# Windowed attention feeding four experts: normalizing outputs instead of probabilities, with a new order of steps

### What is the reference?

```python
# q, k, v: (4, 8, 576, 64); w1: (4, 512, 1024); w2: (4, 1024, 512)
def _attn_ref(q, k, v):
    scores = scale * np.matmul(q, k.transpose(0, 1, 3, 2))
    mask = (rel >= 0) & (rel < 128)              # rel = query position - key position
    scores = np.where(mask, scores + bias[None], -1000000000.0)
    attn = np.exp(scores - np.max(scores, axis=-1, keepdims=True))
    attn = attn / (np.sum(attn, axis=-1, keepdims=True) + 1e-09)
    return np.matmul(attn, v)

x = attn_out.transpose(0, 2, 1, 3).reshape(2304, 512)
p = domain_probs / (domain_probs.sum(-1, keepdims=True) + 1e-09)
for e in range(4):
    out += p[:, e:e + 1] * (np.maximum(x @ w1[e], 0.0) @ w2[e])
```

### What was edited?

- The probabilities are no longer multiplied by the reciprocals of their sums (five VectorE multiplications per head, in place). The exponents go to the transposes as they are. The reciprocals of a head are stored to DRAM, loaded back as a row repeated over 64 partitions, and VectorE multiplies the head's outputs with them as it takes them out of PSUM (before, ScalarE copied them out).
- The split of the transposed probabilities has one buffer instead of two; the product with the values comes one step earlier (two steps behind the exponents, not three).
- In the steps with pieces of rounds, GpSimd and not ScalarE makes the high part of the values; GpSimd and not VectorE makes the low part of the first expert's weights.
- Each round of the three beside the heads takes 8 steps, with 2 or 3 pieces in a step.
- A head's scores may be read into the buffer of probabilities only when the transposes of the head two before are all done (before, the first bank's scores waited for the first half of them).
- All loops are written out; the rounds by themselves are otherwise the same.

```diff
+HOOKS = [(None, H[0], H[1]), (H[2], H[3], None), (H[4], H[5], None), (H[6], H[7], None),
+         (Y[0][0], Y[0][1], Y[0][2]), (Y[1][0], Y[1][1], None), (Y[1][2], Y[2][0], None),
+         (Y[2][1], Y[2][2], None)]
...
+            def store_inv(n):
+                slot = n % INV_SLOTS
+                sp.wait_ge(inv_done, n + 1)
+                sp.dma_start(inv_dram[slot:slot + 1, :].rearrange("a (u p) -> p (a u)", p=P),
+                             inv[n % 2][:, :]).then_inc(inv_out[slot], 16)
+            def load_inv(n):
+                slot, half = n % INV_SLOTS, n % 2
+                sp.wait_ge(inv_out[slot], (n // INV_SLOTS + 1) * 16)
+                need(sp, x_done[0], n - 1)
+                need(sp, x_done[1], n - 1)
+                sp.dma_start(inv_bc[half * DH:(half + 1) * DH, :],
+                             inv_dram[slot:slot + 1, 0:SEQ].to_broadcast([DH, SEQ])).then_inc(inv_in[half], 16)
...
             # GpSimd
+            for j in range(STEPS):
+                if live(j - 2):
+                    v_split(j - 2)
+                if live(j + 2):
+                    q_low(j + 2)
+                    k_low(j + 2)
+                for c in FIRST_CHUNKS.get(j, ()):
+                    weights_lo(c)
...
             # VectorE
-                    for u in range(UNITS):
-                        row = probs[pp][0:ROWS[u], PCOL[u]:PCOL[u + 1]]
-                        dve.tensor_scalar(row, row, inv[0:ROWS[u], u:u + 1], None, ALU.mult)\
-                           .then_inc(probs_done[u], 1)
...
+            def add_bias(n, b):
...
+                dve.wait_ge(scores_ready[b], n + 1)
+                need(dve, pt_ready[1], n - 1)
...
+            def outputs(n):
+                b, h = divmod(n, HEADS)
+                half = n % 2
+                rows = slice(half * DH, (half + 1) * DH)
+                dve.wait_ge(inv_in[half], (n // 2 + 1) * 16)
+                for lot, (_, q0, q1) in enumerate(LOTS):
+                    dve.wait_ge(o_ready[lot], n + 1)
+                    dve.tensor_tensor(x_kt[rows, h // 2, b * SEQ + q0:b * SEQ + q1],
+                                      o_bank[lot][0:DH, O_COL[lot]:O_COL[lot] + q1 - q0], inv_bc[rows, q0:q1],
+                                      ALU.mult).then_inc(x_done[lot], 1)
...
+            for j in range(STEPS):
+                if live(j):
+                    add_bias(j, 2)
+                    negate_max(j)
+                if live(j + 2):
+                    make_k_hi(j + 2)
+                if live(j - 3):
+                    outputs(j - 3)
+                if live(j - 2):
+                    transposed_lo(j - 2)
+                hook(j - 1, 2, piece)
+                if live(j - 1):
+                    reciprocals(j - 1)
...
+                hook(j, 0, piece)
+                if live(j + 1):
+                    add_bias(j + 1, 0)
+                    add_bias(j + 1, 1)
+                hook(j, 1, piece)
...
             # TensorE
+            for j in range(STEPS):
+                if live(j + 1):
+                    scores(j + 1, 0)
+                    scores(j + 1, 1)
+                hook(j, 0, piece)
+                if live(j - 2):
+                    attend(j - 2, 0)
...
+                    attend(j - 2, 1)
+                if live(j + 1):
...
+                    scores(j + 1, 2)
+                hook(j, 1, piece)
+                if live(j - 1):
+                    transposes(j - 1)
+                hook(j, 2, piece)
```

More of the change, by code:

```diff
@@ L77 @@
 PTCOLS = 2 * BANKC
+ALONE = HEADS + 3
+STEPS = NHEAD + 3
+BESIDE = (STEPS - ALONE) // HEADS
 PARTS = [range(0, 3), range(3, 6), range(6, FT)]
[L82 to L94, removed]
+H = [("h", _f, 0) for _f in range(FT)]
+Y = [[("y", _t, _i) for _i in range(len(PARTS))] for _t in range(TILES)]
+HOOKS = [(None, H[0], H[1]), (H[2], H[3], None), (H[4], H[5], None), (H[6], H[7], None),
+         (Y[0][0], Y[0][1], Y[0][2]), (Y[1][0], Y[1][1], None), (Y[1][2], Y[2][0], None),
+         (Y[2][1], Y[2][2], None)]
+UNITS_A_ROUND = FT + TILES
+FIRST_CHUNKS = {}
+_c = 0
+for _j, _n in enumerate([0, 1, 2, 1, 2, 1, 2, 1, 2, 2, 2, 4, 4, 4, 4]):
+    FIRST_CHUNKS[_j] = range(_c, _c + _n)
+    _c += _n
+assert _c == 2 * CHUNKS
+INV_SLOTS = 4
+S2_ALONE = ALONE - 2
 def attention_experts(nc, qk, va, vb, dp, w1, w2, out):
@@ L173, in attention_experts @@
         bias_in = [sem(f"bias_in{i}") for i in range(2)]
+        inv_in = [sem(f"inv_in{i}") for i in range(2)]
+        inv_out = [sem(f"inv_out{i}") for i in range(INV_SLOTS)]
         v_zeroed = sem("v_zeroed")
@@ L212, in need @@
         def need(eng, s, value):
-            if not isinstance(value, int) or value > 0:
+            if value > 0:
                 eng.wait_ge(s, value)
[L217 to L249, removed]
+        def live(n):
+            return 0 <= n < NHEAD
@@ new lines, in hook, with chunk_of, tile_chunks, chunk_place @@
+        def hook(j, n, piece):
+            if ALONE <= j < STEPS:
+                r, at = divmod(j - ALONE, HEADS)
+                if HOOKS[at][n]:
+                    piece(r, *HOOKS[at][n])
+        def chunk_of(e, which, c):
+            return (2 * e + (which == "w2")) * CHUNKS + c
+        def tile_chunks(e, which, f):
+            at = chunk_of(e, which, f * PER_TILE)
+            return range(at, at + PER_TILE)
+        def chunk_place(c):
+            m, at = divmod(c, CHUNKS)
+            return m // 2, m % 2, slice(at * CHUNK, (at + 1) * CHUNK)
@@ L251, in group_cols @@
         def group_cols(g):
-            a, c = g // PAIR_ROUNDS, (g % PAIR_ROUNDS) * GROUP
-            return x_cut[:, bass.ds(a, 1), :, bass.ds(c, GROUP)].rearrange("p a k c -> p (a k) c")
+            return x_kt[:, :, g * GROUP:(g + 1) * GROUP]
         def tiled(xg):
             return xg[:, :].rearrange("p (k c) -> p k c", k=KT)
[L259 to L265, removed]
@@ L288, in attention_experts, with heads_of, refilled @@
[L288 to L295, removed]
+        def heads_of(g):
+            return (((g + 1) * GROUP - 1) // SEQ + 1) * HEADS
+        def refilled(r):
+            e, g = divmod(r, GROUPS)
+            if g == GROUPS - 1 and e < NEXP - 1:
+                return e + 1, "w1"
+            if g == 0:
+                return e, "w2"
+            return None
@@ new lines, in load_bias, with load_chunk @@
+            def load_bias(n):
+                need(sp, scores_read[2], n - 1)
+                at = (n % HEADS) * SPAN
+                sp.dma_start(bias[n % 2][:, :], bias_dram[:, at:at + SPAN]).then_inc(bias_in[n % 2], 16)
+            def load_chunk(c):
+                s = c % STAGES
+                need(sp, stage_free[s], c // STAGES)
+                e, two, cols = chunk_place(c)
+                src = (w2 if two else w1)[e:e + 1, :, cols]
+                sp.dma_start(stage[s][:, :], src.rearrange("a p c -> (a p) c")).then_inc(stage_in[s], 16)
@@ L334, in _ @@
+            load_qk(0)
+            load_qk(1)
+            for c in range(STAGES):
+                load_chunk(c)
             sp.wait_ge(v_zeroed, 3)
-            load_v(0, 0)
+            load_v(0)
             sp.dma_start(share[:, :], dp).then_inc(dp_in, 16)
-            load_qk(2, 0)
-            load_qk(3, 1)
-            load_v(1, 1)
+            load_qk(2)
+            load_qk(3)
+            load_v(1)
             sp.wait_ge(bias_made, HEADS)
             sp.dma_start(bias_dram, bias_all[:, :]).then_inc(bias_kept, 16)
[L343 to L356, removed]
-                if js + 3 > LAST_TURN and live(js + 3):
-                    load_qk(j + 3, js + 3)
-                if hook:
-                    hook(0)
-                    hook(1)
-                if js - 1 > V_LAST_TURN and live(js - 1):
-                    load_v(j - 1, js - 1)
-                if hook:
-                    hook(2)
@@ L367, in piece @@
-            def piece(r, kind, n, part):
-                if r == 0 and kind == "h":
-                    for c in tile_chunks(n):
-                        if c + STAGES < CHUNKS:
-                            load_chunk(0, "w2", c + STAGES)
-            for j in range(4):
-                step(j, j)
-            turns = (LAST_TURN - 4) // 2
-            with sp.Fori(2, turns) as i:
-                step(i * 2, 4)
-                step(i * 2 + 1, 5)
-            for j in range(2 * turns, ALONE):
-                step(j, j)
@@ L381, in _ @@
-            for c in range(STAGES):
-                load_chunk(0, "w2", c)
-            shared(step, piece)
-            def load_w(e, which):
-                for c in range(CHUNKS):
-                    load_chunk(e, which, c)
-            load_w(1, "w1")
-            with sp.Fori(1, NEXP - 1) as e:
-                load_w(e, "w2")
-                load_w(e + 1, "w1")
-            load_w(NEXP - 1, "w2")
-            base = (NEXP - 1) * ROUNDS
-            with sp.Fori(0, ROUNDS) as g:
+            sp.wait_ge(bias_kept, 16)
@@ new lines, in _ @@
```

(288 more changed lines are left out.)

447 lines of the change are left out of this document (99 added, 348 removed).

### What did one profiled run look like?

One profiled execution on the slowest core, in us unless ns is written; L12 is line 12 of the kernel. 1 busy time (PEld: TensorE's weight loads), 2 busy tenths in 40 slices (PEclk: granted clock), 3 DMA queues, 4 the chain that ended last, 5 costly groups with the idle time before them and its releaser, 6 DMA issues.

```text
span 1031.0 us, 14874 instructions
## 1 busy us (share of the span) xinstructions
PE 959.0 (93%) x5504; PEld 856.2 (83%) x5504; DVE 478.1 (46%) x1146; ACT 332.4 (32%) x848; POOL 132.2 (13%) x115
## 2 busy tenths in 40 slices
PE   3766888888899999999999999999999999999998
PEld 3666776776798899988998899889998899889987
DVE  6999997897952224332222254222222452222221
ACT  4766755564652113221211133111211341112200
POOL 4765433242410000000000000000000000000000
PEclk9988998999999999999999999999999999999999
DMA  7654442433300002110000022000000220000000
GB/s 214 162 129 118 123 105 69 97 82 89 79 20 20 1 1 82 42 42 0 0 0 0 1 82 71 11 0 0 0 0 8 73 62 31 31 21 20 20 31 31
DMA packets 37965, 50.72 MB, mean 49 GB/s; under 512 B 7072, under 2 KB 31392, under 8 KB 37792
## 3 DMA queue, kind: packets, MB, share of 16 engines
q1 hardware_dynamic: 37920, 50.13, 18.2%
HBM read 44.34 MB, written 5.77 MB: 49 GB/s over the span
## 4 chain that ended last, share of the span: by engine, by line
PE 79%; DVE 17%; issue 1%; DMA 1%; SPq 0%; ACT 0%; POOL 0%; DVEq 0%; POOLq 0%; ACTq 0%
PE bank L893 37%; PE bank L879 35%; DVE probs L718 9%; PE bank L819 3%; PE bank L865 3%; DVE probs L684 2%; DVE pt_lo L665 2%; DVE k_hi L640 1%; DVE w_lo L609 1%; PE bank L800 1%; DVE h_lo L741 1%; DMA bias_dram<-bias_all 1%; DVE xg_lo L602 0%; DMA qk_main<-qk 0%; DMA bias<-bias_dram 0%
## 5 line engine op out<-in xcount | busy, mean ns | idle before, releaser
L562 ACT ACTIVATE h_hi<-bank 128x384 fp32r<-128x384 f32 x192 | 94.2, 491 | 566.5 <-PE bank L879 566.5
L879 PE MATMUL bank<-xg_hi,w_hi 128*128 128x384 f32 x768 | 258.7, 337 | 0.1
L879 PE MATMUL bank<-xg_lo,w_hi 128*128 128x384 f32 x768 | 257.0, 335 | 0.0
L879 PE MATMUL bank<-xg_hi,w_lo 128*128 128x384 f32 x768 | 256.9, 335 | 0.0
L893 PE MATMUL bank<-w_hi,h_hi 128*128 128x512 f32 x576 | 230.2, 400 | 6.2 <-DVE acc L750 6.2
L893 PE MATMUL bank<-w_hi,h_lo 128*128 128x512 f32 x576 | 228.5, 397 | 0.0
L893 PE MATMUL bank<-w_lo,h_hi 128*128 128x512 f32 x576 | 228.4, 396 | 0.0
L741 DVE SCALAR_TENSOR_TENSOR h_lo<-bank,h_hi 128x384 fp32r<-128x384 f32 x192 | 106.9, 557 | 238.8 <-ACT h_hi L562 238.8
L879 PEld LDWEIGHTS bank<-xg_hi,w_hi 128*128 128x128 f32 x768 | 144.5, 188 | 1.7 <-issue 0.7
L879 PEld LDWEIGHTS bank<-xg_hi,w_lo 128*128 128x128 f32 x768 | 144.5, 188 | 0.9
L879 PEld LDWEIGHTS bank<-xg_lo,w_hi 128*128 128x128 f32 x768 | 144.3, 188 | 0.0
(11 more groups left out here) (61 smaller groups left out, 895.3 us busy)
## 6 DMA issues: line engine op xcount, KB each, us to landing
stage<-w SPq DMA_DIRECT2D x128, 128.0 KB, 2.3
qk_main<-qk SPq DMA_DIRECT2D x50, 288.0 KB, 4.2
out<-acc SPq DMA_DIRECT2D x18, 256.0 KB, 2.0
qk_aside<-qk SPq DMA_DIRECT2D x14, 288.0 KB, 4.4
bias<-bias_dram SPq DMA_DIRECT2D x30, 128.0 KB, 2.5
v_main<-va SPq DMA_DIRECT2D x27, 128.0 KB, 3.8
bias_dram<-bias_all SPq DMA_DIRECT2D x1, 1024.0 KB, 5.5
v_aside<-va SPq DMA_DIRECT2D x5, 128.0 KB, 3.3
```

What stands on the lines that cost most here:

```text
L562: act.activation(h_hi[:, f * GROUP:(f + 1) * GROUP], banks[f % len(banks)][:, 0:GROUP], ACT.Relu).then_inc(h_hi_done[f], 1)
L879: last = pe.matmul(banks[f % len(banks)][:, 0:GROUP], wt[:, w], xt[:, at], start=n == 0, stop=n == 3 * KT - 1)
```

### What were the times without the change?

| | |
|---|---|
| time, median of 3 (lowest to highest) | 1038.36 us (1038.23 to 1040.33) |
| the profiled execution | span 1031.0 us |
| PE busy | 959.0 us, 93% |
| VectorE (DVE) busy | 478.1 us, 46% |
| ScalarE (ACT) busy | 332.4 us, 32% |
| GpSimd (POOL) busy | 132.2 us, 13% |
| PE busy from 20 to 80 us | 43.97 of 60 us, DVE 56.34 |
| PE busy from 180 to 230 us | 43.23 of 50 us, DVE 45.02 |
| PE busy from 380 to 900 us | all of it |

### What was predicted before the run?

It took a new loop through VectorE and TensorE to bound the steps with heads, TensorE the rest unchanged. 15 us lost in steps alone, about even or 2 us better beside pieces, made 13 to 15 us more: 1052 us, 1028 to 1076.

### Did it help?

Slower: a run takes 10.6% more time than it did.

The change made the kernel slower: 1147.56 us (1144.24 to 1149.36) against 1038.3 us, a ratio of 1.106 with a 95% interval of 1.102 to 1.109. The profiled execution spans 1145.9 us.

The account below looks back on a forecast made before the run.

Parts of the forecast that it names:

- the loop through the engines: Steps with heads: transposes, VectorE's reads, casts, scaling and split, 27 products, next transposes; 7.7 to 8.1 us, about 10.2 beside pieces.
- the trip of the reciprocals through DRAM: Steps with heads: storing reciprocals and loading them back was claimed to have a step or more of slack.
- the split of a hidden tile: VectorE's one hidden split, counted in the loop beside pieces, in a step of about 10.2 us.
- The steps alone: The 11 steps with heads before pieces of rounds begin: about 6.3 us each before, to lose about 1.4 us each, 15 us.
- the steps beside pieces: The 23 steps of heads with pieces of rounds: 10.2 us each before and after, about even, perhaps 2 us better.

### Why was the prediction wrong?

The forecast was 1052 us, 1028 to 1076; the kernel took 1147.56 us. The direction was right, and the cause it named was at work, but that cause is the smaller one: the loop through the engines cost 38 us of the 109, the store of the reciprocals 71.

- **The main cause was called free.** The prediction said that the trip of the reciprocals through DRAM has a step or more of slack, and put it at nothing. That held for VectorE, which waited for the row only 13.3 us in all, and not for the queue that carries it, which stood behind the store for 259.9 us. The kernel's SyncE issues all transfers one after the other and waits for each store before it goes on, and the store took 9.8 us, so store, wait and four issues came round every 12.9 us on average, longer than the 10.4 us of the loop named below. With the store as 128 runs of 20 bytes instead of 640 elements of 4 bytes (the row then comes back in another order), and nothing else changed, it landed in 2.1 us and the kernel took 1076.9 us, as without any trip (1076.5 us). The slow store therefore costs 71 of the 109 us. Issuing the load of the row a step later gave back only 29 us: the store still took 9.9 us, and the load of the row behind it took 10.2 us for one head, whose trip of 21.2 us then filled about two steps. How the other 42 us divide between the store's own time and the loads that it delays was not separated.
- **The prediction looked at when data are needed, and gave the store no duration.** No row of before has such a store, but the diff did show what to doubt: a view that spreads each partition's five values 512 bytes apart, and a wait between that store and the next loads. The Trainium skill's page "DMA: Bandwidth & Descriptors", section "Rules for kernel authors", says that a non-contiguous last dimension becomes one descriptor per element. The trace agrees: packets under 512 B rose from 7072 to 28576, (28576 - 7072) / 32 = 672 per head, and with the store as runs of 20 bytes to 12192 only, 160 per head; the 512 fewer per head are just 640 - 128.
- **The loop was there.** The prediction said that VectorE may read a head's scores only when the transposes of the head two before are done, and that a loop of transposes, VectorE's work and products so closes. With the store made fast the chain is that loop, and with a third buffer of probabilities, which removes the wait, the time fell from 1076.9 to 1008.4 us. Beside pieces the loop was put at 10.2 us and measured 10.5 in one step and 10.4 on average, in part by luck: the parts it named add up to 10.4 or more, and the split of a hidden tile that it counted does not lie on the measured loop, while VectorE's share of it is 5.1 us instead of 4.6.
- **The steps alone were mis-sized.** The loop without pieces was put at 7.7 to 8.1 us and took 10.4 us. The products with the values were taken at 1.8 us, a price from a stretch where TensorE is busy; in the loop they took 3.06 us (1.3 us more). Negating, casting keys and scaling outputs were put at 1.4 us, an estimate without a row, and took 2.45 us (56.69 to 59.14 us in one step). So the steps alone lost 33 us (117.6 against 84.9 us at their end), not 15, and the steps beside pieces 10 us rather than none. Even with the trip free, the kernel would have come out at the upper end of the range, 1076.5 us.
- **What the change removed was worth something.** Without the multiplication of the probabilities, but with neither the slow store nor the closed loop, the kernel is 29 us faster than before. The gain was hidden behind two waits that the change brought along. That kernel still gets its row of reciprocals in another order; what the right order costs at this speed was not measured.

Both prices that were too low for the steps alone, of the negation and of the products, stood in the chain of the kernel before:

```profile
57.44 1.34 DVE neg_max L707
...
64.57 3.04 PE bank L819 x27
```

### What carries over to other kernels?

Before a detour through DRAM is called free, price its transfers by their number of separate elements and not by their bytes alone, and price a wait on an issuing queue by everything that is issued behind it. When work is taken off an engine, look for the wait that now closes the shortest loop through all engines, and price the loop's parts from stretches where TensorE waits as it will in that loop.

### What was not expected of the hardware?

Writing 2.5 KB to DRAM took 9.8 us as 640 elements of 4 bytes and 2.1 us as 128 runs of 20 bytes, in the same place of the same queue. Transfers issued around the slow store shared its lateness: with nothing but the store's layout changed, values took 8.4 us instead of 3.4 and bias 7.5 instead of 2.5. The Trainium skill's page "DMA: Bandwidth & Descriptors", section "Queues, rings and completion order", says that each DMA engine consumes a ring's descriptors in order; these landings agree with it.

TensorE's clock fell after its waits. In the kernel with the store as runs of 20 bytes it idled some 3 us before the products of the steps alone, and the granted clock was 0.73 from 20 to 122 us, a mixture of 1.2 and 2.4 GHz, against 0.93 from 20 to 90 us before. In one step it had idled 3.3 us when the products began at 60.59 us; after the first few each took 0.31 instead of 0.22 us. The granted clock was 1.00 in the wait itself (59.0 to 60.59 us) and 0.50, the lower level, from 61.0 to 63.2 us. The window (start and end, length, busy us and count of PE, PEld, DVE, ACT, POOL, granted clock, DMA share, GB/s) of that kernel's steps alone, with the first few us beside pieces:

```profile
20.00:122.00 102.00, 60.15 (x440) 53.34 (x440) 57.15 (x192) 48.63 (x151) 56.12 (x58) 0.73 0.56 136
```

Beside pieces, from 122 to 340 us, TensorE was busy 177.6 of 218 us and the granted clock was 0.94. This kernel's loop, which leaves TensorE waiting, is thus longer than its parts measured in busy stretches: the 27 products took 3.06 us in the steps alone and 1.76 us beside pieces.
